# Second routing: room summed in PSUM, closed experts masked in one operation, taken tokens' one-hots kept, rows renumbered

## The edit

- The room of each expert stays in PSUM: a first matmul writes 383.5, and each phase's matmul adds the (now negative) counts of tokens taken. `room` in SBUF and its subtraction are gone.
- A closed expert is masked by `min(logit, room * 1e35)` in one operation; the flag `taken` is kept as 0 or 1 and is carried from phase to phase, so that the masked logits of taken tokens stay as they are.
- The one-hots of taken tokens are multiplied out and added up in `chosen_c`, in steps j = 1 and j = 2 of the next phase's search, between the comparisons and the wait for the counts; one-hots alternate between two buffers. The last phase adds the rest.
- The rows of the intermediate arrays are renumbered: token c * 128 + p now lies in row p * 24 + c. The tables get a second index, `dest_i`, for the final scatter, on a third count of `tables`.

```diff
@@ dve_positions (exact)
-                nc.vector.tensor_reduce(e_b[0:1, 0:1], room[0:1], AX, ALU.min)
+                nc.vector.tensor_reduce(e_b[0:1, 0:1], ps_s[0:1, 2, 0:E], AX, ALU.min)
@@ dve_routing1
+            nc.vector.scalar_tensor_tensor(t2b[:], at, float(TILES), m_open[:], ALU.mult, ALU.add)
...
-            nc.vector.tensor_tensor(put_i[:], t2[:], m_open[:], ALU.add).then_inc(puts_known, 1)
+            nc.vector.scalar_tensor_tensor(put_i[:], t2b[:], -1.0, ids, ALU.add, ALU.add).then_inc(puts_known, 1)
@@ pe_experts2
-            pe.wait_ge(tables, 2)
+            pe.wait_ge(tables, 3)
@@ pool_experts2
-                nc.gpsimd.tensor_copy(dest_now[:], rows2_i[:, bass.ds(e * CB, CB)]).then_inc(dest_copied, 1)
+                nc.gpsimd.tensor_copy(dest_now[:], dest_i[:, bass.ds(e * CB, CB)]).then_inc(dest_copied, 1)
...
             gather(0)
+            pool.wait_ge(tables, 3)
@@ pe_routing2
+            def take_room(n, first):
+                pe.wait_ge(rise_open, n + 1)
+                nc.tensor.matmul(room_left, ones_f[0:WAYS, 0:P], rise, start=first, stop=True, skip_group_check=True).then_inc(tallied, 1)
...
-                pe.wait_ge(rise_open, ph + 1)
-                nc.tensor.matmul(ps_s[:, 2, 0:E], ones_f[0:WAYS, 0:P], rise, start=True, stop=True).then_inc(tallied, 1)
+                take_room(ph + 1, False)
@@ dve_routing2, place
-                nc.vector.tensor_scalar(taken, bucket, th[:, 0:1], 2.0 * SHUT, ALU.is_ge, ALU.mult)
-                dve.wait_ge(tallied, ph + 1)
-                done(nc.vector.tensor_tensor(room, room, ps_s[:, 2, 0:E], ALU.subtract))
-                done(nc.vector.scalar_tensor_tensor(wide, exp_b(room, C), 2.0 * SHUT, col_b(taken, C), ALU.mult, ALU.add))
-                done(nc.vector.scalar_tensor_tensor(lw, wide, -SHUT, by_token if ph == 0 else lw, ALU.add, ALU.min))
+                if ph == 0:
+                    nc.vector.tensor_scalar(taken, bucket, th[:, 0:1], None, ALU.is_ge)
+                else:
+                    nc.vector.scalar_tensor_tensor(taken, bucket, th[:, 0:1], taken, ALU.is_ge, ALU.max)
+                if last:
+                    dve.drain()
+                    pick_taken(ph)
+                    done(nc.vector.tensor_tensor(chosen_c, chosen_c, picked_c, ALU.add))
+                    dve.wait_ge(tallied, ph + 2)
+                    done(nc.vector.tensor_scalar(room_open, room_left, 0.0, None, ALU.is_gt))
+                    done(nc.vector.scalar_tensor_tensor(picked_c, col_b(taken, C), 0.5, exp_b(room_open, C), ALU.is_lt, ALU.mult))
+                    nc.vector.tensor_tensor(em(one_hot_bf, C), chosen_c.rearrange("p c e -> p e c"),
+                                            picked_c.rearrange("p c e -> p e c"), ALU.add).then_inc(r_v, 1)
+                    return
+                dve.wait_ge(tallied, ph + 2)
+                done(nc.vector.scalar_tensor_tensor(lw, exp_b(room_left, C), 2.0 * SHUT, by_token if ph == 0 else lw, ALU.mult, ALU.min))
                 find_best(lw)
-                if last:
-                    nc.vector.tensor_tensor(em(one_hot_bf, C), lw.rearrange("p c e -> p e c"), cols(m), ALU.is_equal).then_inc(r_v, 1)
-                else:
-                    nc.vector.tensor_tensor(m_open, m, taken, ALU.add)
-                    fill_buckets()
-                    nc.vector.tensor_tensor(hot_c, lw, col_b(m_open, C), ALU.is_equal)
+                nc.vector.scalar_tensor_tensor(m_open, taken, 2.0 * SHUT, m, ALU.mult, ALU.add)
+                fill_buckets()
+                nc.vector.tensor_tensor(HOTS[1 - ph % 2], lw, col_b(m_open, C), ALU.is_equal)
+
+            def pick_taken(ph):
+                done(nc.vector.tensor_tensor(chosen_c if ph == 0 else picked_c, HOTS[ph % 2], col_b(taken, C), ALU.mult))
@@ dve_routing2, phase
                     if j == 0:
-                        done(nc.vector.tensor_scalar(room_open, room, 1.0, None, ALU.max))
+                        if ph == 0:
+                            dve.wait_ge(tallied, 1)
+                        done(nc.vector.tensor_scalar(room_open, room_left, 0.5, 1.0, ALU.add, ALU.max))
+                    if j == 1 and ph > 0:
+                        pick_taken(ph - 1)
+                    if j == 2 and ph > 1:
+                        done(nc.vector.tensor_tensor(chosen_c, chosen_c, picked_c, ALU.add))
@@ tables_of
+                done(nc.vector.tensor_scalar(gate[:, 0:BLK2], ids[:, 0, :], float(P), None, ALU.mult))
                 nc.vector.tensor_tensor(rows2_i[:], pos[:, 0:BLK2], ids[:, 0, :], ALU.add).then_inc(sem_of, 1)
+                nc.vector.tensor_tensor(dest_i[:], gate[:, 0:BLK2], ids[:, 1, :], ALU.add).then_inc(sem_of, 1)
```

More of the change, by code:

```diff
@@ L203, in program @@
         above_b, equal_b = grid(above_.bitcast(bf16), E, BLK1), grid(equal_.bitcast(bf16), E, BLK1)
-        hot_c = grid(cum_[:, 0:NE // 2].bitcast(bf16), BLK1, E)
+        hot_c, hot_d = [grid(cum_[:, NE // 2 * a:NE // 2 * (a + 1)].bitcast(bf16), BLK1, E) for a in range(2)]
         ge = grid(ge_.bitcast(bf16), BLK1, WAYS)
@@ L218, in program @@
         rows2_i = sb("rows2_i", [P, BLK2], i32)
+        dest_i = sb("dest_i", [P, BLK2], i32)
         rows2_now = sb("rows2_now", [P, CB], i32)
@@ L1140, in dve_positions @@
             if exact and first:
-                nc.vector.scalar_tensor_tensor(slow_i[:], e_b[0:1, 0:1], 0.0, e_a[0:1, 0:1], ALU.is_lt, ALU.max).then_inc(decided, 1)
+                nc.vector.scalar_tensor_tensor(slow_i[:], e_b[0:1, 0:1], -1.0, e_a[0:1, 0:1], ALU.is_lt, ALU.max).then_inc(decided, 1)
             if not exact:
@@ L1861, in pool_experts2 @@
             with pool.If(pool.value_load(slow_i[0:1, 0:1], min_val=0, max_val=1) > 0):
-                pool.wait_ge(slow_tables, 1)
+                pool.wait_ge(slow_tables, 2)
             pool.wait_ge(tables, 2)
             gather(0)
+            pool.wait_ge(tables, 3)
             by_expert(pool, expert)
@@ L1878, in program @@
                                                 code_taken, key_i, key_j)]
-                       + [v[:, 0:TILES, :] for v in (lw, t3, wide, hot_c, ge)]
+                       + [v[:, 0:TILES, :] for v in (lw, t3, hot_c, ge)]
                        + [em(v, TILES) for v in (equal_flat, above_flat)])
+        HOTS = [hot_c[:, 0:TILES, :], hot_d[:, 0:TILES, :]]
+        chosen_c, picked_c = [v.rearrange("p (c e) -> p c e", e=E) for v in (above_flat, equal_flat)]
+        room_left = ps_s[:, 2, 0:E]
         def pe_routing2(pe):
@@ L1889, in pe_routing2, with count_above @@
             nc.tensor.matmul(ps_t[:, 0:2], ones_f[0:2, 0:P], diag, start=True, stop=True).then_inc(span_spread, 1)
-            def count_above(at):
+            def count_above(at, hots):
                 for part in range(PARTS):
@@ L1895, in count_above @@
                     for c in range(CUTS[part], CUTS[part + 1]):
-                        last = nc.tensor.matmul(ps_t[0:WAYS, 0:E], ge[:, c, :], hot_c[:, c, :], start=(c == 0), stop=(c == TILES - 1))
+                        last = nc.tensor.matmul(ps_t[0:WAYS, 0:E], ge[:, c, :], hots[:, c, :], start=(c == 0), stop=(c == TILES - 1))
                 last.then_inc(counted, 1)
@@ L1903, in move @@
                                  skip_group_check=True).then_inc(moved, 1)
+            def take_room(n, first):
+                pe.wait_ge(rise_open, n + 1)
+                nc.tensor.matmul(room_left, ones_f[0:WAYS, 0:P], rise, start=first, stop=True, skip_group_check=True).then_inc(tallied, 1)
             def phase(ph):
                 for j in range(FAST):
-                    count_above(ph * FAST + j)
+                    count_above(ph * FAST + j, HOTS[ph % 2])
                     if j == FAST - 1:
@@ L1919, in slow_phase @@
                 for j in range(SLOW):
-                    count_above(at + j)
+                    count_above(at + j, HOTS[0])
                     move(at + j, j % FAST)
@@ L1926, in slow_phase @@
                 nc.tensor.matmul(ps_pT[:, 0, 0:n], ones_b[:], above_flat, start=True, stop=True).then_inc(ranked, 1)
+            take_room(0, True)
             for ph in range(PHASES):
@@ L1942, in dve_routing2 @@
         def dve_routing2(dve, m, m_open, t2, t2b, left, taken, hi, lo, bucket, code_now, code_all, code_taken, key_i, key_j,
-                         lw, t3, wide, hot_c, ge, equal_b, above_b):
+                         lw, t3, hot_c, ge, equal_b, above_b):
             def done(_):
@@ L2017, in dve_routing2 @@
             nc.vector.tensor_scalar(span[:, 1:2], span[:, 1:2], -1.0, None, ALU.mult).then_inc(span_made, 1)
-            nc.vector.memset(room, float(CAP))
+            nc.vector.tensor_scalar(rise, ones_f[0:WAYS, 0:E], (CAP - 0.5) / WAYS, None, ALU.mult).then_inc(rise_open, 1)
             dve.wait_ge(span_spread, 1)
@@ L2039, in tables_of @@
                 ids = ps_t[:, 0:2 * BLK2].rearrange("p (s b) -> p s b", s=2)
```

(10 more changed lines are left out.)

## What the kernel has to compute

```python
def _moe2_ref(x, w_gate, w1, w2):
    cap = N // E                       # N = 3072, E = 8
    order = np.argsort(-(x @ w_gate).flatten())
    for idx in order:
        tok, e = int(idx) // E, int(idx) % E
        if assigned[tok] >= 0 or counts[e] >= cap:
            continue
        assigned[tok] = e
        counts[e] += 1
    for e in range(E):
        mask = assigned == e
        out[mask] = np.maximum(x[mask] @ w1[e], 0.0) @ w2[e]
```

## The kernel as it stood

| | us |
|---|---|
| median of three (lowest, highest) | 1025.74 (1023.62, 1027.13) |
| the profiled execution | 1021.94 |
| its span in the trace | 1019.9 |
| first comparison of the search to the first expert matmul of round two | 637.55 to 733.80 |
| VectorE busy in 649 to 715 (66 us) | 38.41 |
| TensorE busy there, granted clock | 29.36, 0.50 |
| TensorE busy in 732 to 1020 (288 us), granted clock | 277.81, 0.99 |

### Its profile

The page is one execution under the profiler, slowest core; times in us unless marked ns, Lnnn a source line. Parts: engine busy times, 40 slices in busy tenths (PEclk is TensorE's granted clock), DMA queues, the critical chain, the costliest instruction groups (busy, mean ns, idle before and its releaser), DMA issues.

```text
span 1019.9 us, 21774 instructions
## 1 busy us (share of the span) xinstructions
PE 900.6 (88%) x6180; PEld 756.0 (74%) x6181; DVE 667.1 (65%) x1800; ACT 451.5 (44%) x984; POOL 279.7 (27%) x277
## 2 busy tenths in 40 slices
PE   5889999984899999999999995444799999999996
PEld 3777777773588888888888784333489899898985
DVE  5678888768676968868787776555454645364521
ACT  4788888856434353525525251000133434342410
POOL 2122332300333434343343333100203313321311
PEclk9899999997899999999999998555799999999999
DMA  9577767352351615525343433000225353635100
GB/s 218 116 159 164 169 160 176 95 194 84 118 208 44 210 62 185 178 69 205 119 140 115 138 115 131 23 2 1 64 92 218 126 205 123 226 113 194 63 31 31
DMA packets 148735, 129.69 MB, mean 127 GB/s; under 512 B 104476, under 2 KB 116916, under 8 KB 148532
## 3 DMA queue, kind: packets, MB, share of 16 engines
q1 hardware_dynamic: 137696, 99.68, 32.7%
q0 software_dynamic: 10784, 28.99, 8.6%
q10 hardware_dynamic: 180, 0.11, 0.0%
HBM read 107.91 MB, written 20.85 MB: 126 GB/s over the span
## 4 chain that ended last, share of the span: by engine, by line
PE 71%; DVE 9%; issue 6%; SPq 5%; DMA 3%; ACT 2%; DVEq 2%; ACTq 0%; POOL 0%; POOLq 0%
PE ps_s L1291 15%; PE ps_o L1314 14%; PE ps_o L1724 9%; PE ps_s L1708 7%; PE ps_pT L1708 7%; PE ps_s L1724 4%; PE ps_t L1896 2%; PE ps_pT L1302 2%; DMA qn<-in_q 2%; PE ps_o L525 2%; SPq L2141 2%; DVE product L1530 1%; PE ps_pT L508 1%; PE ps_t L1277 1%; PE ps_s L495 1%
## 5 line engine op out<-in xcount | busy, mean ns | idle before, releaser
L1314 PE MATMUL ps_o<-w_split_parts,hs 128*128 x696 | 166.6, 395 | 3.1 <-issue 2.0
L1291 PE MATMUL ps_s<-w_split_parts,xs 128*128 x696 | 165.5, 393 | 2.4 <-ACT xs L1399 1.4
L1314 PEld LDWEIGHTS ps_o<-w_split_parts,hs 128*128 128x128 f32 x696 | 128.6, 188 | 30.2 <-issue 4.0
L1530 DVE SCALAR_TENSOR_TENSOR product<-y_sb,wg_all 128x512 bf16<-128x512 f32 x224 | 145.6, 687 | 7.7 <-issue 2.9
L1291 PEld LDWEIGHTS ps_s<-w_split_parts,xs 128*128 128x128 f32 x696 | 128.6, 188 | 28.1 <-issue 2.8
L841 ACT ACTIVATE arena_p<-arena_p,min_s 128x256 f32<-128x256 f32 (+1 forms) x192 | 92.3, 484 | 26.9 <-DVE min_s L706 26.4
L1724 PE MATMUL ps_o<-w_split_parts,hs 128*128 128x512 f32 x384 | 94.2, 397 | 0.0
L1521 DVE TENSOR_TENSOR w_split_parts<-raw,w_split_parts 128x1024 f32 (+1 forms) x68 | 78.7, 1219 | 19.2 <-ACT w_split_parts L1418 18.0
L1724 PEld LDWEIGHTS ps_o<-w_split_parts,hs 128*128 128x128 f32 x384 | 70.2, 188 | 16.0 <-ACT hs L1760 2.9
L1806 DVE TENSOR_TENSOR w_split_parts<-raw,w_split_parts 128x1024 fp32r<-128x1024 f32 x56 | 68.6, 1225 | 19.6 <-ACT w_split_parts L1768 19.5
L1407 ACT ACTIVATE hs<-ps_pT 128x512 fp32r<-128x512 f32 x58 | 31.6, 597 | 111.3 <-PE ps_pT L1302 111.3
(11 more groups left out here) (309 smaller groups left out, 1735.4 us busy)
## 6 DMA issues: line engine op xcount, KB each, us to landing
raw<-in_moe_w SPq DMA_DIRECT2D x32, 2048.0 KB, 9.3
kn<-in_k SPq DMA_DIRECT2D x32, 192.0 KB, 3.5
qn<-in_q SPq DMA_DIRECT2D x32, 192.0 KB, 3.5
vn<-in_v SPq DMA_DIRECT2D x32, 192.0 KB, 2.8
x_rows<-arena_x SPq DMA_DIRECT2D x96, 64.0 KB, 1.6
va<-in_v SPq DMA_DIRECT2D x32, 120.0 KB, 2.6
wg_rows<-in_moe_w_gate SPq DMA_DIRECT2D x1, 2048.0 KB, 7.3
va<-in_v SPq DMA_DIRECT2D x32, 40.0 KB, 2.6
```

Of the source, the lines that this page charges most:

```text
L1291: last = nc.tensor.matmul(ps_s[:, f, :], xs[:, a, c * P:(c + 1) * P], weights(par, w, cols), start=(n == 0), stop=(n == len(passes) - 1))
L1314: last = nc.tensor.matmul(ps_o[:, bank, :], hs[:, a, c * P:(c + 1) * P], weights(par, 2 + w, slice(c * DM, (c + 1) * DM)), start=(n == 0), ...
L1530: nc.vector.scalar_tensor_tensor(product[:, e % 2, :], y_sb[:], 1.0, wg_all[:, e, :], ALU.mult, ALU.mult, accum_out=log_now[:, e:e + 1])
```

## Measured

Run time stayed within half a per cent, down by 0.36%.

The changed kernel takes 1020.97 us (median of ten, 1018.7 to 1022.86), the kernel before 1023.54 us in its ten (1022.75 to 1028.65). The ratio is 0.9964, 95% interval 0.9948 to 0.9979: 0.36% faster, which on 1023.54 us is 3.7 us (2.1 to 5.3 us by the interval). It is not the quotient of the two medians, which lie only 2.57 us apart.

The account below looks back on a forecast made before the run. Routing was taken as bound by one chain of TensorE and VectorE taking turns, nothing overlapping. Gains of 4.0 (six phases) and 0.4 (last phase) less 0.1 (index table) gave 4.3 us: 1021.4 us, range 1018.8 to 1024.0.

Parts of the forecast that it names:

- The chain sets the time, so VectorE's steps count in full: Between the expert rounds, six routing phases each drop a subtraction (0.23 us) and a wide operation (0.44 us): 4.0 us gained.
- The mask's operand in PSUM costs nothing more: In each phase's masking, the remaining wide operation reads its room from PSUM; its length was taken as unchanged.
- The kept one-hots are free in the waits: In six phases, new wide multiplications and additions, 0.44 us each, stand in VectorE's 0.65 us wait for counts: cost nothing.
- The last phase gains 0.4 us: Last routing phase: two operations overrun the 0.36 us room wait by about 0.5 us; three wide steps become one (0.86 us).
- The second index costs 0.1 us: At the end of the routing, the extra index table for the renumbered rows costs 0.1 us.
- The renumbered rows matter by at most 1 us: First-round scatter loses rising order, final scatter gets it; at most 1 us either way expected from the landings.

## Looking back

### Why the prediction was right

The prediction was 1021.4 us, a gain of 4.3 us out of six shorter phases (4.0), the last phase (0.4) and a dearer index table (-0.1). Measured were 1020.97 us and a ratio of 0.9964 (0.9948 to 0.9979), 3.7 us of 1023.54. The main cause of the outcome is VectorE work taken out of a chain in which VectorE and TensorE take turns: with a small subtraction and one operation over 192 elements gone, a routing phase lasts 10.37 us instead of 11.03 us wherever no other wait lengthens it, which in the trace is so in five of six. With a copy of the room and a second wide operation put back into the changed kernel, the phase was 11.04 us again and the ratio 1.0009 (0.9992 to 1.0026).

That the time itself came out within 0.43 us is partly luck. The 4.3 us were taken off 1025.74 us, the median of three executions of the kernel before; in ten its median was 1023.54 us, and taken off that they give 1019.2 us, 1.7 us below the measured median of the changed kernel. What the runs bear out is the ratio: 0.9958 by the forecast, inside the measured interval.

Point by point:

- **The chain sets the time, so VectorE's steps count in full.** Right. 0.67 us was forecast per phase from start to start of the two dropped operations (0.23 and 0.44 us); the phase shrank by 0.66 us. The busy time of the small subtraction is only 0.16 us: in a chain the start-to-start distance is the price. The Trainium skill, VectorE: DVE Perf Modes, Rules for kernel authors, advises to keep down the number of chained operations rather than of semaphores; the dropped 8-element subtraction, worth 0.23 us in every phase, agrees.
- **The mask's operand in PSUM costs nothing more.** Right: 0.36 us from PSUM, 0.36 us from SBUF, both f32 over 192 elements. The Trainium skill, VectorE: DVE Perf Modes, The perf-mode tier table, rates an f32 `tensor_tensor` at 1x from SBUF and from PSUM alike; that is stated for a two-input operation of another kind, but the equal times fit it.
- **The kept one-hots are free in the waits.** Right, and shown, though an addition was sized at 0.44 us and took 0.34 us in the chain. In the changed kernel the idle time ahead of the counts went from 0.65 to 0.38 and 0.48 us while the step kept its 1.33 us. With the same operations moved into the chain, the phase was 11.13 us and the ratio 1.0009 (0.9992 to 1.0026).
- **The last phase gains 0.4 us.** Right: 0.36 us.
- **The second index costs 0.1 us.** Right in the trace: from the last one-hots to the first gather 10.78 us instead of 10.70.
- **The renumbered rows matter by at most 1 us.** Not contradicted, but the runs are too coarse to show a bound of 1 us. With the renumbering undone in the changed kernel, the ratio was 0.9968 (0.9953 to 0.9983); on the kernel before alone it gave 1.0011 (0.9996 to 1.0026). The last scatter's start lay 8.38 us ahead of the end with the changed kernel, 8.40 us with the one before. Whether the scatters of round one land later is not shown: only the trace of the kernel before has their landings.
- **What was not foreseen.** The routing stretch gained 3.66 us in the two profiled executions rather than 4.3. Six phases at 0.66 us and the last phase at 0.36 us would give 4.3 us, less 0.08 us for the table. The other 0.6 us is the balance of two waits that the prediction did not price: one of TensorE made the first phase of the changed kernel 1.06 us longer than its others, and one of VectorE made the second phase of the kernel before 0.40 us longer. Whether they take part in the medians is open.

### What to carry to other kernels

In a loop where two engines hand small results to and fro, price each small operation by its start-to-start distance, and multiply by the turns. Then look at each wait: work whose result is not needed in this turn goes between the last hand-over and the wait, as long as it and its drain are shorter than the idle time that the profile shows there (here 0.43 us in 0.65 us). One profiled execution can hide a gain of a third of a per cent behind waits elsewhere: compare the stretch that was changed, and leave the whole to the medians.

### What the runs showed of the hardware

TensorE shows single waits which no other engine ends, and they differ between kernels whose matrix products are the same at that place. In the second search step of the routing the timeline of PE of the changed kernel has

```profile
644.71 0.19 PE L1910 MATMUL ps_o<-arena_t,ones_b 16*128 16x16 bf16 x1 [1.71 <-issue]
```

and that of the kernel with the renumbering alone, whose routing is the old one, has

```profile
642.59 0.19 PE L1905 MATMUL ps_o<-arena_t,ones_b 16*128 16x16 bf16 x1 [1.84 <-issue]
```

All five kernels other than the one before have this wait, of 1.67 to 1.84 us, with the renumbering or without. The first phase lasted 11.43 us in the changed kernel, 11.57 with the renumbering undone, 12.30 with it alone, 11.83 with the one-hots in the chain and 12.18 with the two steps put back, but 11.07 us in the kernel before. Another such wait, near 574 us in round one, was 1.07 us before, 2.17 us after, 1.42 to 1.49 us in three of the experiments and missing in the fourth, the renumbering alone.

VectorE has such a wait in the second phase of the kernel before:

```profile
650.60 0.16 DVE L1969 SCALAR_TENSOR_TENSOR arena_t<-arena_t,step_m 16x16 bf16<-16x16 f32 x1 [0.49 <-issue]
```

That phase lasted 11.44 us there and 11.43, 11.52 and 11.44 us in the three kernels with a longer chain (the renumbering alone, the one-hots in the chain, the two steps put back), each 0.39 to 0.40 us over the length of the undisturbed phases, but 10.37 us in the changed kernel and with the renumbering undone.

The Trainium skill, Runtime: NRT & Kernel Launch, Instruction fetch mechanics, says that instructions are fetched in blocks by a DMA queue of the engine, that crossing a block is mostly hidden, and that a taken branch out of the window forces a fetch before work goes on. In the changed kernel the instruction queues did move packets in both places. The first two lines below are of 566 to 576 us, the third is of 641 to 646 us; columns are packets, MB and share:

```profile
q8 instruction: 2, 0.03, 1.4%
q14 instruction: 2, 0.02, 0.5%
```

```profile
q14 instruction: 2, 0.02, 1.1%
```

But packets and waits do not go together here. The two of the later window moved before 642.2 us, and none moved in the wait itself (643.0 to 644.71 us), nor in the wait of the kernel with the renumbering alone (640.75 to 642.59 us). In 566 to 576 us the kernel before and the one with the renumbering alone moved four packets as well, with a wait of 1.07 us and with none. So no run here ties a wait to a fetch: the cause was not tried and stays open.

The addition of two bf16 tiles of 192 elements took 0.25 us, the multiplication of a bf16 tile by a broadcast f32 column 0.35 us. The Trainium skill, VectorE: DVE Perf Modes, The perf-mode tier table, gives `tensor_tensor` over 2048 elements in SBUF 1224 ns in bf16 and 2293 ns in f32; by these two figures an estimate for 192 elements is 0.1 us less at the bf16 rate. The 0.1 us seen fit that, though the operands differ in their broadcast as well and no run here parts the two.
